# A gated attention and two feed-forward stages on one core: two chunks for the last keys, and another order in the first tiles

### What is the reference?

```python
f = 1.0 / (1.0 + np.exp(-f_logit))                       # [4, 8, 768, 48]
for t in range(S):
    state = f[:, :, t, :, None] * state + np.einsum('bhd,bhe->bhde', k[:, :, t], v[:, :, t])
    y[:, :, t] = np.einsum('bhd,bhde->bhe', q[:, :, t], state)
x = np.ascontiguousarray(y.transpose(0, 2, 1, 3)).reshape(B * S, H * D)   # [3072, 384]
x = (x @ w_a) * (x @ w_b) @ w_out                        # d_ff 1536
p = domain_probs / (domain_probs.sum(-1, keepdims=True) + 1e-09)
for e in range(4):                                       # w1 [4, 384, 1024], w2 [4, 1024, 384]
    out += p[:, e:e + 1] * (np.maximum(x @ w1[e], 0.0) @ w2[e])
```

### Which lines change?

`chunks(u)` is 2 for a unit of a sequence's second half and 3 otherwise; the weighting of the keys, their transposes, the copy of the transposes out of the bank and the key-value products go over that many chunks. In `first_up_1` the three products with the low halves of the second matrix are left out; they are issued in the second tile's product with the first matrix, behind its first three matmuls. The gates on GpSimd do the query first, then the key. `split_hi(3)` on ScalarE stands behind the second output's and the fourth unit's copies. The ends of unit 4 and the limit of unit 5 are one step later, and so are several high and low halves of the weights.

```diff
-    FIRST_OF_2 = dict(CLOSE, logs=-7, sums=-6, decays=-5)
+    FIRST_OF_2 = dict(CLOSE, logs=-7, sums=-6, decays=-5, ends=-4)
+    SECOND_OF_2 = dict(CLOSE, limit=-9)
...
-    HI_AT = dict(zip((4, 6, 7, 9, 10, 12, 13, 18, 22, 25), range(EARLY + AHEAD, R1)))
-    LO_AT = dict(zip((4, 5, 7, 8, 10, 11, 13, 14, 19, 23, 26), range(EARLY + 1, R1)))
+    HI_AT = dict(zip((6, 7, 9, 10, 12, 13, 15, 18, 22, 25), range(EARLY + AHEAD, R1)))
+    LO_AT = dict(zip((4, 7, 8, 10, 11, 13, 14, 16, 19, 23, 26), range(EARLY + 1, R1)))
...
+        def chunks(u):
+            return CPU - 1 if half_of(u) == UPP - 1 else CPU
...
-                eng.activation(krt[:, :], SETS[two(u)][0][:, 0:CPU * P2], ACT.Copy).then_inc(s_krt, 1)
+                eng.activation(krt[:, 0:chunks(u) * P2], SETS[two(u)][0][:, 0:chunks(u) * P2], ACT.Copy).then_inc(s_krt, 1)
...
-            split_hi(3)
             evac_y(1)
             evac_krt(3)
+            split_hi(3)
...
+                eng.wait_ge(s_dec, u + 1)
+                eng.tensor_tensor(q, q, dec[0:P2, :], ALU.mult).then_inc(s_qg, 1)
                 eng.wait_ge(s_inv, u + 1)
                 eng.tensor_tensor(k, k, unit_ring[n][0:P2, F, :], ALU.mult).then_inc(s_kg, 1)
-                eng.tensor_tensor(q, q, dec[0:P2, :], ALU.mult).then_inc(s_qg, 1)
...
-                end = cend[0:P2, u * CPU:(u + 1) * CPU].unsqueeze(2).to_broadcast([P2, CPU, CH])
+                n = chunks(u)
+                end = cend[0:P2, u * CPU:u * CPU + n].unsqueeze(2).to_broadcast([P2, n, CH])
...
-                for cc in range(CPU):
+                for cc in range(chunks(u)):
                     mm = eng.transpose(o[:, cc * P2:(cc + 1) * P2], kr[two(u)][0:P2, cc * CH:(cc + 1) * CH],
...
-                    for cc in range(CPU):
+                    for cc in range(chunks(u)):
                         for n, start in enumerate((0, 64)):
...
             def first_up_1():
                 for k in range(KT):
                     if k == KT - 1:
                         eng.wait_ge(s_ys, FIRST)
                     eng.wait_ge(s_xhi, k + 1)
+                    for m in range(2):
+                        r = PIECES_1.index((m, k, 0))
+                        eng.wait_ge(s_whi, r + 1)
+                        eng.matmul((ps_a, ps_b)[m][:, 0:TB1], wab_hi[:, 0, m, k, :], xs_hi1[0][:, k, :], start=(k == 0),
+                                   stop=False)
+                    r = PIECES_1.index((0, k, 0))
+                    low_done(eng, r)
+                    eng.matmul(ps_a[:, 0:TB1], wab_lo[:, 0, 0, k, :], xs_hi1[0][:, k, :], start=False, stop=False)
                     eng.wait_ge(s_xlo, k + 1)
                     for m in range(2):
-                        split_done(eng, PIECES_1.index((m, k, 0)))
-                        mm = three(...)
...
+                        mm = eng.matmul((ps_a, ps_b)[m][:, 0:TB1], wab_hi[:, 0, m, k, :], xs_lo1[0][:, k, :], start=False,
+                                        stop=(m == 0 and k == KT - 1))
+                        if m == 0 and k == KT - 1:
+                            mm.then_inc(s_upa, 1)
+
+            def first_low_1():
+                for k in range(KT):
+                    low_done(eng, PIECES_1.index((1, k, 0)))
+                    mm = eng.matmul(ps_b[:, 0:TB1], wab_lo[:, 0, 1, k, :], xs_hi1[0][:, k, :], start=False,
+                                    stop=(k == KT - 1))
+                mm.then_inc(s_upb, 1)
...
             def up_1(i, m):
...
+                    if i == 1 and m == 0 and k == 1:
+                        first_low_1()
                     mm = three((ps_a, ps_b)[m][:, 0:TB1], wab_hi[:, f, m, k, :], wab_lo[:, f, m, k, :],
```

More of the change, by code:

```diff
@@ L108, in gated_attention_then_two_ffns @@
     LAST_OF_ALL = dict(TOGETHER, output=8, y=9, store=10)
-    FIRST_OF_2 = dict(CLOSE, logs=-7, sums=-6, decays=-5)
+    FIRST_OF_2 = dict(CLOSE, logs=-7, sums=-6, decays=-5, ends=-4)
+    SECOND_OF_2 = dict(CLOSE, limit=-9)
     UNIT_AT = {(step, J[u] + after): u for u in J
-               for step, after in (FIRST_OF_2 if u == FIRST else LAST_OF_2 if u == 2 * PPB - 1 else CLOSE if u < 2 * PPB else
+               for step, after in (FIRST_OF_2 if u == FIRST else SECOND_OF_2 if u == FIRST + 1 else LAST_OF_2 if u == 2 * PPB - 1 else CLOSE if u < 2 * PPB else
                                    LAST_OF_ALL if u == NU - 1 else TOGETHER).items()}
@@ L1364, in keys @@
                     eng.wait_ge(s_tr, before_in_two(u) + 1)
-                end = cend[0:P2, u * CPU:(u + 1) * CPU].unsqueeze(2).to_broadcast([P2, CPU, CH])
-                eng.tensor_tensor(kr[two(u)][0:P2, :].rearrange("p (c t) -> p c t", t=CH),
-                                  unit_ring[ring(u)][0:P2, K, :].rearrange("p (c t) -> p c t", t=CH), end,
+                n = chunks(u)
+                end = cend[0:P2, u * CPU:u * CPU + n].unsqueeze(2).to_broadcast([P2, n, CH])
+                eng.tensor_tensor(kr[two(u)][0:P2, 0:n * CH].rearrange("p (c t) -> p c t", t=CH),
+                                  unit_ring[ring(u)][0:P2, K, 0:n * CH].rearrange("p (c t) -> p c t", t=CH), end,
                                   ALU.mult).then_inc(s_kr, 1)
```

### What did one profiled run look like?

How to read it: one execution, slowest core, us unless ns; L and a number is a source line. 1 busy time by engine, 2 the same in 40 slices (tenths; PEclk the granted TensorE clock), 3 DMA queues, 4 the chain that set the end, 5 groups by cost and what they waited for, 6 DMA issues and landing times.

```text
span 1312.6 us, 23625 instructions
## 1 busy us (share of the span) xinstructions
PE 1304.4 (99%) x8303; PEld 1281.2 (98%) x8303; DVE 832.9 (63%) x1678; ACT 623.0 (47%) x1259; POOL 548.0 (42%) x560
## 2 busy tenths in 40 slices
PE   8999999999999999999999999999999999999998
PEld 7999999999999999999999999999999999999998
DVE  8865554655533323367777777777677776777765
ACT  7654544444432323344545555445545456544441
POOL 3321211212135766234445644446544447444441
PEclk9999999999999999999999999999999999999999
DMA  8512121221204334022322243322343222343211
GB/s 255 163 50 59 54 62 53 60 62 50 65 8 127 115 118 146 31 88 87 97 89 78 90 133 90 94 88 72 103 126 97 87 71 91 98 132 97 87 59 49
DMA packets 71687, 117.61 MB, mean 90 GB/s; under 512 B 7120, under 2 KB 49808, under 8 KB 71568
## 3 DMA queue, kind: packets, MB, share of 16 engines
q1 hardware_dynamic: 71568, 116.08, 29.1%
HBM read 102.94 MB, written 14.55 MB: 90 GB/s over the span
## 4 chain that ended last, share of the span: by engine, by line
PE 96%; DVE 2%; ACT 1%; DMA 0%; issue 0%; SPq 0%; POOL 0%; DVEq 0%; POOLq 0%
PE bank L1877 12%; PE bank L1879 11%; PE bank L1878 11%; PE bank L2094 10%; PE bank L2095 10%; PE bank L2096 10%; PE bank L1988 8%; PE bank L1990 8%; PE bank L1989 8%; PE bank L1821 2%; PE bank L1872 2%; PE bank L1860 1%; PE bank L2066 1%; PE bank L2065 1%; PE bank L2064 1%; PE bank L1804 1%
## 5 line engine op out<-in xcount | busy, mean ns | idle before, releaser
L1263 POOL TENSOR_TENSOR wu<-w_r,wu 128x640 fp32r<-128x640 f32 (+1 forms) x132 | 200.7, 1522 | 314.7 <-ACT wu L948 314.7
L2094 PE MATMUL bank<-wd,h_hi 128*128 128x384 f32 x768 | 259.8, 338 | 0.5 <-issue 0.3
L2095 PE MATMUL bank<-wd,h_hi 128*128 128x384 f32 x768 | 257.5, 335 | 0.0
L2096 PE MATMUL bank<-wd,h_lo 128*128 128x384 f32 x768 | 257.1, 335 | 0.0
L1670 DVE SCALAR_TENSOR_TENSOR xt<-bank,pn,xt 128x384 f32<-128x384 f32 x288 | 177.1, 615 | 101.1 <-PE bank L2096 91.5
L975 ACT ACTIVATE h_hi<-h 128x384 fp32r<-128x384 f32 x240 | 124.6, 523 | 193.3 <-DVE h L1620 81.5
L1990 PE MATMUL bank<-x_lo,wu 128*128 128x384 f32 x600 | 202.6, 338 | 0.0
L1988 PE MATMUL bank<-x_hi,wu 128*128 128x384 f32 x600 | 201.4, 336 | 0.1
L1989 PE MATMUL bank<-x_hi,wu 128*128 128x384 f32 x600 | 200.8, 335 | 0.0
L1877 PE MATMUL bank<-xs_hi,wab 128*128 128x384 f32 x576 | 198.9, 345 | 0.1
L1878 PE MATMUL bank<-xs_hi,wab 128*128 128x384 f32 x576 | 193.1, 335 | 0.0
(11 more groups left out here) (150 smaller groups left out, 2415.9 us busy)
## 6 DMA issues: line engine op xcount, KB each, us to landing
w_r<-weight_sums SPq DMA_DIRECT2D x120, 320.0 KB, 2.9
raw<-w SPq DMA_DIRECT2D x48, 576.0 KB, 3.9
unit<-fkq SPq DMA_DIRECT2D x28, 504.0 KB, 4.3
v_in<-v_chunks SPq DMA_DIRECT2D x32, 144.0 KB, 4.0
out<-xt SPq DMA_DIRECT2D x24, 192.0 KB, 4.3
weight_sums<-w_s SPq DMA_DIRECT2D x10, 384.0 KB, 4.4
weight_sums<-w SPq DMA_DIRECT2D x40, 64.0 KB, 2.8
raw<-w SPq DMA_DIRECT2D x6, 384.0 KB, 3.3
```

The costliest lines, as they stand in the source:

```text
L1263: eng.tensor_tensor(wu_piece(g, n, 1), wu_raw(g, n), wu_piece(g, n, 0).bitcast(f32), ALU.subtract).then_inc(s_ulo, 1)
L2094: eng.matmul(o, hh, w_hi, start=(f == fs[0]), stop=False)
L2095: eng.matmul(o, hh, w_lo, start=False, stop=False)
L2096: mm = eng.matmul(o, hl, w_hi, start=False, stop=(f == fs[-1]))
```

### What were the times without the change?

| what | value |
|---|---|
| median of 3 runs | 1314.68 us (1314.61 to 1315.08) |
| the profiled execution, and its span | 1314.47 us, 1312.6 us |
| TensorE busy | 1304.4 us, 99% |
| VectorE, ScalarE, GpSimd busy | 832.9, 623.0, 548.0 us |
| chain that ended last, on TensorE | 96% |

### What was expected?

TensorE was taken to bound the kernel. The short chunk's 3.5 us plus 1.0 us at the h_lo waits, with the first tile at nothing net, made 4.5 us: 1314.7 becomes 1310.2 us, range 1308.8 to 1312.3 us.

### Faster or slower?

About level: a run takes 0.23% less time than it did.

| | kernel before | whole change |
|---|---|---|
| median | 1315.14 us (12 runs, 1314.61 to 1316.12) | 1311.57 us (12 runs, 1311.08 to 1314.06) |
| ratio, 95% interval | | 0.9977 [0.9969, 0.9984] |
| profiled execution, span | 1314.47 us, 1312.6 us | 1312.15 us, 1310.4 us |
| TensorE busy | 1304.4 us | 1301.5 us |

The kernel is 0.23% faster, 3.0 us by the ratio and 3.6 us by the medians. Two of the changed kernel's twelve runs, at 1313.82 and 1314.06 us, were granted a clock of 0.997, the others 1.000. The page of the changed kernel shows the same picture as before: TensorE has no room.

A forecast was written before the change was run, and what follows sets the result against it.

The forecast's parts named there:

- the short chunk: TensorE, sixteen second-half units: one transpose of three and two key-value products of six fewer, 0.23 us each, counted as 3.5 us.
- the first tile: Ends earlier; second tile waits for ScalarE's evacuation behind 1.63 us of splits, carries 0.52 us more matmuls: nothing net.
- TensorE bounds the kernel: Whole kernel: TensorE busy 99% of the span, on the chain of waits for 96%; gain is what leaves its queue.
- a deduction: Short units on TensorE: the cost of changing over to the short products stays, so 3.7 us counts as 3.5 us.
- Both waits of the output products for h_lo: TensorE's first output products start 0.36 us late, the second 0.70 us; the new order nearly removes both, 1.0 us.
- The hazard that the prediction named beside it: GpSimd's gates: the query gated ahead of the key can hold the keys and what follows on VectorE; no size given.
- earlier attention evacuations: Attention evacuations come earlier and give back about what the second tile's wait and three more matmuls cost: nothing net.

### Why was the prediction right in its direction and too high in its gain?

The forecast was 1310.2 us, 4.5 us gained. Measured were 1311.57 us and a ratio of 0.9977 [0.9969, 0.9984], 3.0 us gained (3.6 us by the medians). **The main cause of the gain is the shorter last chunk**: with that part alone the kernel took 1312.01 us against 1314.99 us (ratio 0.9978), and with everything but that part it took 1314.80 us (ratio 1.0000 [0.9991, 1.0009]). The range, 1308.8 to 1312.3 us, held; the forecast was too high by one term of the sum (the short chunk, 0.6 us) and by one put at nothing (the first tile, 1.0 us).

- *TensorE bounds the kernel, so what leaves its queue leaves the time.* Right. From the second output product to the end, the six profiles that have the short chunk are 2.68 to 2.97 us shorter than before, whatever the order. The 2.9 us that TensorE's own rows give (next step) account for that, so VectorE's and ScalarE's savings there don't show in the time.
- *A third of 0.29 us of transposes and of 0.41 us of key-value products is 0.23 us a unit, 3.5 us in all after a deduction.* Right mechanism, mis-sized term. Start to start, the transposes went from 0.22 to 0.12 us, a saving of 0.10 us as forecast, but the key-value products from 0.40 to 0.32 us, 0.08 us and not 0.14. Four of twelve records went and a fifth of the time. By these two numbers a record costs 0.02 us, and an estimated 0.16 us stays whatever the count; that it is the changeover between kinds of product is a reading, not shown. 16 times 0.18 is 2.9 us. The prediction took 0.2 us off for this where 0.8 us was due.
- *Both waits of the output products for h_lo, the low half of the hidden product, go nearly away, 1.0 us.* The step as such came about: start to start, 0.53 us became 0.17 us and 0.87 us became 0.37 us, 0.86 us together. The hazard that the prediction named beside it is real: with the query gated first, VectorE waited 1.43 us for the key gate where it had waited 0.45 us, and the second output product still started 0.20 us late. That the gate's order causes this was read from the traces; the old order of the gates alone wasn't tried.
- *The first tile ends earlier, the second waits for ScalarE's copy of the first bank (its evacuation) and carries three more matmuls, and earlier attention evacuations give that back: nothing net.* The wait and the matmuls were foreseen; putting them at nothing is the step that failed. The second tile started 4.86 us after the first, where the profile of before has 4.09 us, and the three matmuls took 0.52 us behind that, against 0.34 us given back. TensorE waited 1.36 us for the evacuation, which stood behind two splits of output weights. Most of that wait hardly needs a late piece: in the new order without the short chunk the splits ran back to back in 1.83 us, near the 1.63 us of the forecast, and TensorE still waited 0.85 us. The other 0.5 us is pieces that had not landed, which happens in the old order too: with the short chunk alone ScalarE waited 0.58 us for one. With the evacuation put ahead of both splits the second tile started 0.97 us sooner after the first, and with the old first tile put back the way from the second tile to the first output product fell from 3.75 to 3.25 us, while the second tile started no later. The new first tile takes TensorE's work out of a time in which it has to wait anyway, and owes it behind the wait. No time of a whole kernel resolves this; it is shown by the profiles, one for each kernel.
- *Earlier attention evacuations help.* Right, and it is the only part of that step with a gain: from unit 2's transposes to unit 3's key-value products the new order takes 4.72 us and the old one 5.06 us.

So in the two profiles the order saves 0.86 us at h_lo and 0.34 us at the evacuations, and pays 0.77 us at the second tile and 0.52 us for the three matmuls behind it: nothing is left. With the short chunk's 2.9 us that makes 2.8 us, against the 3.0 us of the ratio and 3.6 us of the medians. The stretch from unit 2's transposes to the second output product agrees, 21.65 us before and 21.72 us after. Against the other profile of the old order (22.19 us), where a piece came late, it is 0.47 us shorter. Either is less than the times resolve. Which of the single moves in the order is worth anything stays open.

### What carries over to other kernels?

On a saturated engine count what leaves its queue, start to start across the changeover: a third of the products need not be a third of their time. Moving work behind a wait only pays if the wait ends sooner through it; if the wait ends by another engine's queue, the work was free where it was: here it cost 0.52 us behind the wait. And where a transfer lands just in time in one profile, treat its slack as scatter: the six stores ahead of the loads here took from 3.80 to 4.92 us to issue.

### What did the runs show of the hardware?

Two large loads delay the small transfers issued behind them. With two loads of 384 KB issued ahead of the first output's stores, the 24 KB transfers landed 5.4 us after issue (median of six, in one profile), and 2.2 to 2.7 us in the seven profiles without them ahead, though the last of the loads had been issued 5 us before. By the Trainium skill's "DMA: Bandwidth & Descriptors", section "Two DMAs through the same engine are not ordered", the descriptors in one queue of a DMA engine start in order. The trace fits that: the two loads landed 13.9 us (median) after issue, so they were still under way when the small ones were issued behind them. Transfers that merely share the engines' time would be late too, and these rows don't tell the two apart.

GpSimd's time for one product of 112x384 depends on what VectorE does beside it. GpSimd's timeline after the change:

```profile
34.92 2.08 POOL L1177 TENSOR_TENSOR unit<-unit,dec 112x384 f32<-112x384 f32 x1 [8.71 <-ACT dec L909]
36.95 1.01 POOL L1179 TENSOR_TENSOR unit<-unit 112x384 f32<-112x384 f32 x1
```

and VectorE's over the same time:

```profile
35.15 0.95 DVE L1432 TENSOR_TENSOR wo_lo<-raw,wo_hi 128x768 fp32r<-128x768 f32 x1
36.02 0.55 DVE L1445 TENSOR_TENSOR h_sb<-a_sb,bank 128x384 f32<-128x384 f32 x1
38.00 0.42 DVE L1374 TENSOR_TENSOR kr<-unit,cend 112x256 f32<-112x256 f32 x1 [1.43 <-POOL unit L1179]
```

The first product took 2.08 us beside VectorE's split, and the second 1.01 us while VectorE stood still. The Trainium skill's "GPSIMD Engine Reference", section "Key points", says that GpSimd shares its SBUF interfaces with VectorE and contends with instructions of two SBUF inputs. The split has two such inputs, and the two durations agree. Which of the two products it is doesn't matter: in the kernel before, with the key first, the key's took 1.98 us beside a split. And the next unit's key product took 2.55 us, beside a split of 0.95 us and an h_lo of 0.55 us, which has two such inputs too.
